# Causal decayed attention in 64-row chunks, then two expert layers, in float32 on one core: the chunk pipeline's rings made deeper and its work placed further ahead

**Profile.** One profiled execution on the slowest core, in us unless ns is written; L12 is line 12 of the kernel. 1 busy time (PEld: TensorE's weight loads), 2 busy tenths in 40 slices (PEclk: granted clock), 3 DMA queues, 4 the chain that ended last, 5 costly groups with the idle time before them and its releaser, 6 DMA issues. The chain is left out here.

```text
span 1908.4 us, 33523 instructions
## 1 busy us (share of the span) xinstructions
PE 1868.9 (98%) x12142; PEld 1680.0 (88%) x12142; DVE 1206.0 (63%) x2224; ACT 655.8 (34%) x1140; POOL 1087.0 (57%) x934
## 2 busy tenths in 40 slices
PE   7789999999999999999999999999999999999997
PEld 6679989999999999999999999999999999888997
DVE  4776665666667778775655677877765565533533
ACT  3443343333334333333333433333333332323221
POOL 4676656666678666666666776666766663211111
PEclk9999999999999999999999999999999999999999
DMA  6424444554444222221221222222223222312742
GB/s 198 123 83 132 157 151 156 163 165 159 154 149 144 67 67 83 78 84 64 76 69 66 67 78 67 83 67 67 89 91 107 89 78 110 144 44 73 264 175 69
DMA packets 123151, 207.54 MB, mean 109 GB/s; under 512 B 8798, under 2 KB 58334, under 8 KB 123040
## 3 DMA queue, kind: packets, MB, share of 16 engines
q1 hardware_dynamic: 118000, 190.51, 30.0%
q0 software_dynamic: 5040, 15.51, 2.4%
HBM read 157.85 MB, written 49.19 MB: 108 GB/s over the span
## 5 line engine op out<-in xcount | busy, mean ns | idle before, releaser
L1272 DVE SCALAR_TENSOR_TENSOR acc<-pair,Pw,acc 128x512 f32<-128x512 f32 x516 | 386.0, 750 | 233.7 <-PE pair L1602 222.1
L1602 PE MATMUL pair<-W2H,HL 128*128 128x512 f32 x1152 | 450.2, 391 | 0.0
L1601 PE MATMUL pair<-W2L,HH 128*128 128x512 f32 x1152 | 450.0, 391 | 0.0
L1600 PE MATMUL pair<-W2H,HH 128*128 128x512 f32 x1152 | 449.3, 390 | 0.5 <-DVE acc L1266 0.5
L592 POOL TENSOR_TENSOR W1L<-w1raw,W1H 128x512 fp32r<-128x512 f32 (+1 forms) x190 | 192.1, 1032 | 329.4 <-ACT W1H L759 329.4
L1577 PE MATMUL pair<-XHa,W1H 128*128 128x384 f32 x960 | 321.7, 335 | 2.0 <-issue 1.6
L1581 PE MATMUL pair<-XHa,W1L 128*128 128x384 f32 x960 | 321.5, 335 | 0.0
L1579 PE MATMUL pair<-XLa,W1H 128*128 128x384 f32 x960 | 321.4, 335 | 0.0
L782 ACT ACTIVATE HH<-c 128x384 fp32r<-128x384 f32 x288 | 150.8, 526 | 488.8 <-PE pair L1602 324.2
L1602 PEld LDWEIGHTS pair<-W2H,HL 128*128 128x128 f32 x1152 | 216.2, 188 | 45.4
L1600 PEld LDWEIGHTS pair<-W2H,HH 128*128 128x128 f32 x1152 | 216.3, 188 | 43.1 <-DVE acc L1266 0.7
(11 more groups left out here) (214 smaller groups left out, 2928.6 us busy)
## 6 DMA issues: line engine op xcount, KB each, us to landing
w1raw<-in_moe_w SPq DMA_DIRECT2D x96, 512.0 KB, 4.4
w2raw<-in_moe_w SPq DMA_DIRECT2D x96, 512.0 KB, 3.6
sorted_rows<-blank SPq DMA_DIRECT2D x147, 257.0 KB, 3.6
Wa<-in_moe_w SPq DMA_DIRECT2D x7, 2048.0 KB, 8.3
Wb<-in_moe_w SPq DMA_DIRECT2D x7, 2048.0 KB, 9.4
QKV<-qkv SPq DMA_DIRECT2D x36, 384.0 KB, 3.5
nxt<-sorted_rows POOLq DMA_DIRECT2D x23, 257.0 KB, 3.0
Wa<-in_moe_w SPq DMA_DIRECT2D x4, 512.0 KB, 3.4
```

Source lines behind the costliest of these rows:

```text
L1272: ins = nc.vector.scalar_tensor_tensor(tile, psum, weight, tile, ALU.mult, ALU.add)
L1600: mm(dst, HH[:, h, tok], W2H[s][:, m, :], start=(m == 0), stop=False)
L1601: mm(dst, HH[:, h, tok], W2L[s][:, m, :], start=False, stop=False)
L1602: last = mm(dst, HL[:, h, tok], W2H[s][:, m, :], start=False, stop=(m == 1))
```

**Starting point.**

| | us |
|---|---|
| median of 3 runs (lowest, highest) | 1909.1 (1907.48, 1909.83) |
| the profiled execution's own time | 1910.11 |
| its span in the trace | 1908.4 |
| busy in the span: TensorE (PE), VectorE (DVE), GpSimd (POOL), ScalarE (ACT) | 1868.9, 1206.0, 1087.0, 655.8 |
| last start of a matmul of scores times v (L1537), the attention's last | 102.9 |

**Task.**

```python
def _attn_ref(q, k, v):                      # (4, 8, 576, 64) each, float32
    scale = 1.0 / np.sqrt(D_)
    scores = scale * np.matmul(q, k.transpose(0, 1, 3, 2))
    gamma = 1.0 - 2.0 ** (-5.0 - np.arange(H, dtype=np.float32))
    rel = pos[:, None] - pos[None, :]
    Dmat = np.where(rel >= 0, gamma[:, None, None] ** rel[None, :, :], 0.0)
    return np.matmul(scores * Dmat[None], v)
def _moe_ref(x, w_gate, w1, w2):             # x (2304, 512), 8 experts, 512 -> 1024 -> 512
    P = np.exp(x @ w_gate - (x @ w_gate).max())
    for _ in range(8):                       # rows and columns normalised in turn
        ...
    return sum(P[:, e:e + 1] * (np.maximum(x @ w1[e], 0.0) @ w2[e]) for e in range(8))
def _moe2_ref(x, w_gate, w1, w2):            # each token goes to its best expert alone
    ...
```

**Change tried.** QT and VD get six buffers instead of three, SK and ST three instead of two. TensorE transposes k three chunks ahead instead of two and makes the state's step of the next chunk and its scores at the head of a chunk, ahead of q times the state. ScalarE copies states and keys of chunk n + 1 ahead of the output of chunk n. GpSimd's loop over the chunks is unrolled, and both its products for a chunk are of the same chunk, up to five ahead. The first layer's differences of x (`x_term`) go from VectorE to GpSimd, two copies of each of the first five gate groups go from VectorE to ScalarE, and the rest of the gate chain and the remainders of x are spread over several chunks. Gate groups use bank 1, one of them bank 0. GpSimd's sums of the first block of w1 follow the chunks instead of standing between the last ones.

```diff
+RING = 6
...
             t, a = place(f"VD{s}", [P, 2, 2, DH], F32, a)
             VD.append(t)
             t, a = place(f"QT{s}", [P, G, C], F32, a)
             QT.append(t)
-            if s < 2:
-                t, a = place(f"SK{s}", [P, 2, 4, C], F32, a)
-                SK.append(t)
-        assert a <= at_w2
+        for s in range(3):
+            t, a = place(f"SK{s}", [P, 2, 4, C], F32, a)
+            SK.append(t)
+        assert a <= at_x
         a = at_h
-        for s in range(2):
+        for s in range(3):
...
             t, a = place(f"ST{s}", [P, 2, 2, DH], F32, a)
             ST.append(t)
+        for s in range(2):
             t, a = place(f"PT{s}", [P, 2, 2, C], F32, a)
             PT.append(t)
...
+
+        GB, GATE_FREE = (1, 1, 1, 0, 1, 1), (0, 4, 8, 0, 12, 20)
+
+        def states(n):
+            return n // NC * (NC - 1) + min(n % NC, NC - 1)
...
+                nc.gpsimd.tensor_tensor(QT[n % RING][:, :, :], QKV[c][:, 0, :, :], qd[c][:, :, :],
...
+                nc.gpsimd.tensor_tensor(VD[n % RING][:, :, :, :].rearrange("p a o d -> p (a o) d"),
+                                        QKV[c][:, 2, :, :], vdecay[:, c, :].unsqueeze(2).to_broadcast([P, 4, DH]),
...
+            def first_x_term(i):
+
+                x = Xf[0]
+                if i == 0:
+                    pool.wait_ge(s_x, 2 + GATES[1][2] + 1)
+                    one, two = x[:, 0::2, 1, :], x[:, 0::2, 0, :]
+                if i == 1:
+                    pool.wait_ge(s_t, 1)
+                    one, two = x[:, 1::2, 1, :], Tf[:, 0, :, :]
+                if i == 2:
+                    one, two = x[:, 1::2, 1, :], x[:, 0::2, 1, :]
+                if i == 3:
+                    pool.wait_ge(s_t, 2)
+                    one, two = x[:, 1::2, 0, :], Tf[:, 1, :, :]
+                nc.gpsimd.tensor_tensor(Tf[:, i, :, :], one, two, ALU.subtract).then_inc(s_t, 1)
...
-            decay_q(0, 0)
-            for c in range(NC):
-                if c < NC - 1:
-                    pool.wait_ge(s_qd, c + 1)
-                if c >= 2:
-                    pool.wait_ge(s_o, c - 1)
-                decay_q((c + 1) // NC, (c + 1) % NC)
-                decay_v(0, c)
-            with pool.Fori(1, B - 1) as b:
-                for c in range(NC):
-                    pool.wait_ge(s_o, b * NC + c - 1)
-                    decay_q(b + (c + 1) // NC, (c + 1) % NC)
-                    decay_v(b, c)
-            for c in range(NC):
-                pool.wait_ge(s_o, (B - 1) * NC + c - 1)
-                if c < NC - 1:
-                    decay_q(B - 1, c + 1)
-                decay_v(B - 1, c)
-                if c in (6, 7):
-                    w1_sum(0, 2 * c - 12)
-                    w1_sum(0, 2 * c - 11)
+            for n in range(B * NC):
+                b, c = n // NC, n % NC
+                if 0 < n < NC:
+                    pool.wait_ge(s_qd, n)
+                if n >= RING:
+                    pool.wait_ge(s_o, n - RING + 1)
+                decay_q(b, c, n)
+                decay_v(b, c, n)
+                if n in (19, 21, 23, 25):
+                    first_x_term((19, 21, 23, 25).index(n))
+            for i in range(4):
+                w1_sum(0, i)
             def step(k, q):
                 for i in range(4):
...
-            def keys(n):
-                act.wait_ge(s_kT, n + 1)
-                nc.scalar.activation(SK[n % 2][:, :, 2:4, :], both(SKP)[:, :, 2:4, :], ACT.Copy).then_inc(s_sk, 1)
-
-            def chunk(b, c):
-                n = b * NC + c
-                if c < NC - 1:
-                    act.wait_ge(s_stp, b * (NC - 1) + c + 1)
+            def copied(n, parts):
+                nc.scalar.activation(SK[n % 3][:, :, parts, :], both(SKP)[:, :, parts, :], ACT.Copy).then_inc(s_sk, 1)
+
+            def states_keys(n):
+
+                if n % NC < NC - 1:
+                    act.wait_ge(s_stp, states(n) + 1)
                 if n + 2 < B * NC:
                     act.wait_ge(s_kT, n + 3)
-                if n > 1:
-                    act.wait_ge(s_st, (n - 1) // NC * (NC - 1) + (n - 1) % NC)
-                parts = slice(0 if c < NC - 1 else 2, 4 if n + 2 < B * NC else 2)
-                if parts.start < parts.stop:
-                    nc.scalar.activation(SK[n % 2][:, :, parts, :], both(SKP)[:, :, parts, :],
-                                         ACT.Copy).then_inc(s_sk, 1)
+                if n > 2:
+                    act.wait_ge(s_st, states(n - 2))
+                copied(n, slice(0 if n % NC < NC - 1 else 2, 4 if n + 2 < B * NC else 2))
+
+            def chunk(n):
+                if n + 1 < B * NC - 1:
+                    states_keys(n + 1)
                 act.wait_ge(s_o, n + 1)
-                at = (b // 2 * NC + c) * C
+                b, at = n // NC, (n // NC // 2 * NC + n % NC) * C
                 nc.scalar.activation(Xf[at // W][:, :, b % 2, at % W:at % W + C].rearrange("p (a b) i -> p b a i", b=2),
                                      both(OBP, 2), ACT.Copy).then_inc(s_x, 1)
+
+            def gate_copy(g, part):
+
+                at = bank[GB[g]]
+                if part == 0:
+                    act.wait_ge(s_gate, g + 1)
+                    if g > 0:
+                        act.wait_ge(s_gsum, 2 * g)
+                    nc.scalar.activation(GS[:, :], at[2 * SQ:P, 0:W], ACT.Copy).then_inc(s_gcopy, 1)
...
             act.wait_ge(s_x, 2)
-            keys(0)
-            keys(1)
+            for n in range(2):
+                act.wait_ge(s_kT, n + 1)
+                copied(n + 1, slice(2, 4))
+            states_keys(0)
             for n in range(B * NC):
-                chunk(n // NC, n % NC)
+                chunk(n)
+                for g in range(NG - 1):
+                    if n in (GATES[g][2] + 2, GATES[g][2] + 3):
+                        gate_copy(g, n - GATES[g][2] - 2)
+                if n in (16, 22, 24, 25, 27):
+                    x_hi(0, (16, 22, 24, 25, 27).index(n))
                 if n == 31:
                     w1_hi(0, 0, 0)
                     w1_hi(0, 0, 1)
-                if n in (20, 22, 24, 26, 28):
-                    x_hi(0, (20, 22, 24, 26, 28).index(n))
...
-                    ins = nc.vector.tensor_copy(ST[1][:, :, :, :], SK[n % 2][:, :, 0:2, :])
+                    ins = nc.vector.tensor_copy(ST[1][:, :, :, :], SK[n % 3][:, :, 0:2, :])
                 else:
-                    dve.wait_ge(s_st, n // NC * (NC - 1) + c)
-                    ins = nc.vector.tensor_tensor(ST[(c + 1) % 2][:, :, :, :], ST[c % 2][:, :, :, :],
-                                                  SK[n % 2][:, :, 0:2, :], ALU.add)
+                    dve.wait_ge(s_st, states(n))
+                    ins = nc.vector.tensor_tensor(ST[(c + 1) % 3][:, :, :, :], ST[c % 3][:, :, :, :],
+                                                  SK[n % 3][:, :, 0:2, :], ALU.add)
                 ins.then_inc(s_st, 1)
-
-            def x_term(sb, i):
...
+            def gate_sum(g, part):
+
+                rows, at = (2 - part) * SQ, bank[GB[g]]
+                dve.wait_ge(s_gcopy, 2 * g + part + 1)
+                nc.vector.tensor_tensor(at[0:rows, 0:W], at[0:rows, 0:W], GS[0:rows, :], ALU.add).then_inc(s_gsum, 1)
+
+            def gate_tokens(g, parts):
                 m = 2 * GATES[g][0] + GATES[g][1]
-                dve.wait_ge(s_gate, g + 1)
                 if g < NG - 1:
-                    link(nc.vector.tensor_copy(GS[:, :], bank[RB][2 * SQ:P, 0:W]))
-                    link(nc.vector.tensor_tensor(bank[RB][0:2 * SQ, 0:W], bank[RB][0:2 * SQ, 0:W], GS[:, :], ALU.add))
-                    link(nc.vector.tensor_copy(GS[0:SQ, :], bank[RB][SQ:2 * SQ, 0:W]))
-                    link(nc.vector.tensor_tensor(bank[RB][0:SQ, 0:W], bank[RB][0:SQ, 0:W], GS[0:SQ, :], ALU.add))
+                    dve.wait_ge(s_gsum, 2 * g + 2)
...
+                    dve.wait_ge(s_gate, NG)
                     dve.wait_ge(s_gs, 1)
...
+                for k in parts:
                     nc.vector.transpose(LX[k * SQ:(k + 1) * SQ, m * TPB:(m + 1) * TPB, :],
-                                        bank[RB][0:SQ, 0:W].rearrange("r (t k i) -> r k t i", t=TPB, k=P // SQ)[:, k, :, :]
+                                        bank[GB[g]][0:SQ, 0:W].rearrange("r (t k i) -> r k t i", t=TPB, k=P // SQ)[:, k, :, :]
...
+            def x_lo_half(i, a, done=None):
+
+                part = (Xf[0][:, 0::2, 0, :], Tf[:, 1, :, :], Tf[:, 0, :, :], Xf[0][:, 1::2, 0, :], Tf[:, 2, :, :])[i]
+                dve.wait_ge(s_xh, i + 1)
+                ins = nc.vector.tensor_tensor(XL[i][:, a, :], part[:, a, :], XH[i][:, a, :].bitcast(F32), ALU.subtract)
+                if done is not None:
+                    ins.then_inc(done, 1)
...
             mask(0)
+            state(0)
             for n in range(B * NC):
-                if n % NC < NC - 1:
-                    state(n)
                 if n < B * NC - 1:
                     mask(n + 1)
```

(127 more changed lines are left out.)

16 lines of the change are left out of this document (removed).

**Forecast.** No engine was taken as full in the attention; only TensorE's idle time, about 25 us, could be won. Taking 6 of 8 us of engine waits and nothing from issue gave 1909.1 - 6 = 1903 us, 8 in 10 between 1894 and 1908.5.

**Effect.** The edit cost 0.64% of the run time.

The changed kernel takes 1920.85 us (median of 4 runs, 1920.09 to 1924.89) beside 1908.8 us of the kernel before: ratio 1.0064, 95% interval 1.0051 to 1.0077, so 12 us slower, while 6 us faster was forecast. (A ratio is formed from the single runs and need not be the quotient of the two medians.) The profiled execution took 1920.09 us, its span is 1918.3 us.

The account below looks back on a forecast made before the run.

Parts of the forecast that it names:

- 6 of 8 us of waits for engines: Attention, TensorE: waits for the state (3.9 us), mask (2.0), output's copy (1.3) and small ones, about 8 us; 6 go.
- TensorE's unexplained idle time, 14 us: Attention, TensorE: idle time that nothing in the profile releases, some 14 us in pieces over 1 us; the change leaves it.
- GpSimd's added work: Attention, GpSimd: four differences of 128x768, about 2.3 us each, 9 us more; counted as no loss, since six buffers let it run ahead.
- VectorE's relief: Late attention, VectorE: 2.8 us of gate copies leave, with as much small-row work and the differences; gate chain stops blocking the mask.
- The rival named in the prediction: Attention to first expert step: GpSimd falls behind, holds TensorE, and x's splits come late; about 1913 us; slower had chance 0.11.

**Why the prediction was wrong.**

The forecast was 1903 us, 6 faster; measured were 1920.9 us, 12 slower, outside the range and on the other side.

The main cause: the change moved k's transposes on TensorE from second to fourth place in a chunk. ScalarE's single copy of states and keys cannot begin before the transposes end, the next chunk's state products cannot begin before that copy ends, and only one set of matmuls is left between. TensorE waited 12.7 us for that copy in 26 chunks; in the kernel before it did not wait for it between 14 and 103 us. With nothing but TensorE's order put back to that of before, the changed kernel took 1909.9 us beside 1910.7 of the kernel before (ratio 1.0000, 0.9989 to 1.0011); with the transposes one place later still it took 1932.4.

Point by point:

- The prediction took 6 of 8 us of waits for engines away, by the deeper rings and the earlier scores and states. That was right as far as it went: waits for the state, the mask and the output's copy fell from 7.2 to 0.8 us. The step that failed is a term left out of the sum. The new place of the transposes was priced at nothing, while what counts is where in the chunk the set stands, and what waits for it. The gain of 6.4 us was paid back by the 12.7 us.
- A second cost was not in the sum: the mean granted clock of TensorE over the stage fell from 0.96 to 0.91, and its busy time rose by 4.1 us for nearly as many matmuls. What in the changed kernel lowered the clock was not tested by itself; with the order put back it was 0.96 again. Idle time up 5.9 us and busy time up 4.1 make nearly all of the 10.6 us by which the stage got longer. The first output also came 1.9 us later, and 2.7 us came back behind the stage, where the kernel before had one more stall and some matmuls at half clock. Together that is the difference of the spans, 1918.3 - 1908.4 = 9.9 us.
- The prediction counted TensorE's unexplained idle time, 14 us, as a fixed cost beside the waits for engines, so that what is taken from the waits is gained. This was wrong too, and the 6 us would not have come even with the good order. With TensorE's order of before, waits for engines fell from 8.3 to 4.2 us, the unexplained stalls rose from 14.1 to 18.4, and nothing was gained. Those stalls are waits for code. They stand 124 matmuls apart or a multiple of that, which with the weight loads and semaphore waits is 256 instructions, one 16 KB transfer, and in the kernel before all 13 of over 0.5 us ended 2.2 to 2.8 us after such a transfer had started. Four kernels that differ in waits, loads and instruction count pass the stage at 4.0 to 4.2 us per 124 matmuls. From the good order at 1909.9 us, a tenth fewer instructions on TensorE for the same result (four matmuls for a set of transposes instead of eight) brought idle time from 22.9 to 5.9 us and the kernel to 1902.9 us; a fifth more instructions brought it to 1922.3. The same fewer instructions in the kernel before, with its waits and a lower clock, brought nothing (1909.3 us). So the supply of code is a second limit beside the waits, not a term added to them.
- The prediction counted no loss for GpSimd's added work, since six buffers let it run ahead. Right: TensorE waited 0.5 us for GpSimd's product of v, and with three buffers the changed kernel took 1922.9 us (ratio 1.0062, with six 1.0064). VectorE's relief mattered as little there: with its work put back 1924.8 us. The rival named in the prediction, GpSimd falling behind and the splits of x reaching the first expert step late, was not it: the one wait for such a split was 1.2 us and had been 0.8.

Partly open is why the changed kernel, at 4.7 us per 124 matmuls, still shows 14 us of stalls for code. In the kernel before the next transfer started 1.2 to 2.0 us after a stall had ended, in 12 cases of 13. In the changed kernel it started 3.2 to 3.5 us after in five of 11. So code was asked for later there; that TensorE's own waits delay the request would explain it, but was not tested. Open is why with four-matmul transposes the changed kernel fell to the lower clock (0.69 on average) and took 1933.7 us.

**What to carry to other kernels.**

When a set of work is moved ahead, follow each consumer round to the same engine: work that shares a copy or a semaphore with an earlier set holds that too, and what counts is how much of the engine's own work stands between producer and consumer within one round. Unexplained idle time that recurs every so many instructions should be held against the starts of the code transfers and counted as a pace, not as a cost beside the waits. Where waits and pace are close to each other, taking away one of them brings nothing: here fewer waits alone took 1909.9 us, fewer and larger instructions alone 1909.3, both together 1902.9. And run a change of many parts in parts: here one reordering hid what the others could give.

**What the runs showed of the hardware that was not expected.**

- TensorE stalls at whole multiples of 256 of its own instructions (124 matmuls, 124 weight loads and 8 waits on semaphores between two stalls at 23.28 and 27.23 us of the kernel before), 0.6 to 1.8 us each in that kernel; where instructions were most dense the stalls were 3.9 us apart. 135 of 138 of them in 16 traces ended 2.1 to 3.0 us after the start of a 16 KB transfer of code. With 72 matmul records per chunk instead of 80 only three of over 0.5 us were left in the stage.
- Two sets of matmuls that depend on each other back to back (q times the state, then the output products into the same PSUM) leave the weight loads idle 0.3 us, 10.1 us in 33 chunks.
- VectorE's addition of the state took 426 ns in the median in the kernel before and 755 in the changed one. The length follows from when GpSimd's product ends: in the changed kernel all 24 additions that began while a GpSimd operation was running ended 0.28 us after it (in the chunk shown above, at 53.61 and 53.33 us), and the four that found GpSimd free took 426 ns. The mask, which reads one of its inputs from PSUM, took 403 to 426 ns in all 36 chunks. The longer additions cost nothing here, since TensorE did not wait for them.
- A transpose of 64x64 by 64-row, 128-column weights takes 293 ns where one of 64 columns takes 231. Halving the instructions so makes the set longer (0.66 us against 0.44); it paid 7 us with TensorE's order of before, and nothing in the kernel before.
